# Chunk inputs loaded two periods ahead, a gate of three engine passes, a reordered first chunk, and the first pair moved on two queues

## The diff under test

The load of chunk c's r, k and w is issued at `between(c - 2, 0.56)` and no longer at `between(c - 1, 0.45)`. The first MLP's gate was three passes on ACT and a maximum on DVE; it is now relu(h/2 + 1/2) and a square on ACT, and min(., 1) with max(h, .) in one DVE instruction. The copy of the transposed keys on ACT stands before the step's gate and no longer behind it. For the chunks of the raw tiles the products r*k*u go to `x_new` and no longer over r, so they don't wait for the queries. The first chunk's scores no longer wait for the copy of the transposed keys, and its last pair is moved by one DMA on SP and one on ACT's queue, ahead of most weight slots on SP.

```diff
--- before.py
+++ after.py
@@ -157,7 +157,6 @@
         restart = sb("restart", [P, NJ, CW], BF16)
         ones_bd = sb("ones_bd", [P, P], F32R)
         minus_one = sb("minus_one", [P, 1])
-        one = sb("one", [P, 1])
         one_half = sb("one_half", [P, 1])
 
 
@@ -268,7 +267,6 @@
 
             h_done = sem("h_done")
             half_done = sem("half_done")
-            rest_done = sem("rest_done")
             square_done = sem("square_done")
             sigmoid_done = sem("sigmoid_done")
             h_free = sem("h_free")
@@ -312,6 +310,10 @@
 
                 return acc_ps[0] if c == 0 else x_ps[0]
 
+            def part_rk(c):
+
+                return x_new[:, :, :].rearrange("p j c -> p (j c)") if tile_of[c].raw else part_r(c % 2)
+
             def x_result(c):
 
                 t = tile_of[c]
@@ -349,7 +351,7 @@
                             wait(sp, down_done, last1 * FS + n - FS + 1)
                         sp.dma_start(w_raw[:, n % FS, :], weights_in[n]).then_inc(w_loaded[n % FS], 16)
 
-                    def move_last_pair(c):
+                    def move_last_pair(c, halves=HEADS):
 
                         t = tile_of[c]
                         if t.raw:
@@ -357,7 +359,7 @@
                         else:
                             wait(sp, x_hi_done, c + 1 - raw_chunks)
                             wait(sp, x_lo_done, c + 1 - raw_chunks)
-                        for rows in HEADS:
+                        for rows in halves:
                             src, dst = slice(rows.start, rows.start + D), slice(rows.start + D, rows.stop)
                             if t.raw:
                                 x = x_raw[t.index % 2]
@@ -398,7 +400,7 @@
 
                     due = by_step(("v", lambda c: FINISH[c - 2] + 1, range(2, CHUNKS)),
                                   ("move", lambda c: FINISH[c] + 2, range(1, CHUNKS)),
-                                  ("rkw", lambda c: between(c - 1, 0.45), range(3, CHUNKS)))
+                                  ("rkw", lambda c: between(c - 2, 0.56), range(3, CHUNKS)))
 
                     if chunked:
                         sp.dma_start(rkw[0][:, 2 * NT:RKW], rkw_in[0, :, 2 * NT:RKW]).then_inc(first_w_loaded, 16)
@@ -406,15 +408,15 @@
                         sp.dma_start(u_col[:, :, 0], u_in).then_inc(u_loaded, 16)
                         sp.dma_start(rkw[1][:, :], rkw_in[1]).then_inc(rkw_loaded[1], 16)
                         sp.dma_start(vv[0][:, :], v_in[0]).then_inc(v_loaded[0], 16)
-                        for n in range(4):
+                        for n in range(5):
                             load_slot(n)
-                        sp.dma_start(vv[1][:, :], v_in[1]).then_inc(v_loaded[1], 16)
-                        for n in range(4, FS):
+                        move_last_pair(0, HEADS[:1])
+                        for n in range(5, FS):
                             load_slot(n)
-                            if n == 7:
+                            if n == 6:
+                                sp.dma_start(vv[1][:, :], v_in[1]).then_inc(v_loaded[1], 16)
+                            if n == 8:
                                 load_rkw(2)
-                            if n == 9:
-                                move_last_pair(0)
                     else:
                         for n in range(FS):
                             load_slot(n)
@@ -466,17 +468,20 @@
 
                         b = c % 2
                         wait_inputs(pool, c)
-                        wait(pool, r_dec_done, c + 1)
-                        nc.gpsimd.tensor_tensor(part_r(b), part_r(b), part_k(b), ALU.mult).then_inc(rk_done, 1)
+                        if tile_of[c].raw:
+                            wait(pool, rk_lo_done, c)
+                        else:
+                            wait(pool, r_dec_done, c + 1)
+                        nc.gpsimd.tensor_tensor(part_rk(c), part_r(b), part_k(b), ALU.mult).then_inc(rk_done, 1)
                         wait(pool, u_loaded, 16)
                         wait(pool, rk_done, c + 1)
-                        nc.gpsimd.tensor_tensor(pairs(part_r(b)), pairs(part_r(b)), u_col[:, :, :].to_broadcast([P, NJ, C]), ALU.mult
+                        nc.gpsimd.tensor_tensor(pairs(part_rk(c)), pairs(part_rk(c)), u_col[:, :, :].to_broadcast([P, NJ, C]), ALU.mult
                                                 ).then_inc(urk_done, 1)
 
                     def products_lo(c):
                         wait(pool, rk_hi_done, c + 1)
                         wait(pool, dg_done, c)
-                        nc.gpsimd.tensor_tensor(rk_lo[:, :], part_r(c % 2), rk_hi[:, :].bitcast(F32), ALU.subtract
+                        nc.gpsimd.tensor_tensor(rk_lo[:, :], part_rk(c), rk_hi[:, :].bitcast(F32), ALU.subtract
                                                 ).then_inc(rk_lo_done, 1)
 
                     def add_range(c):
@@ -573,7 +578,7 @@
                     def products_hi(c):
                         wait(act, urk_done, c + 1)
                         wait(act, dg_done, c)
-                        nc.scalar.activation(rk_hi[:, :], part_r(c % 2), ACT.Copy).then_inc(rk_hi_done, 1)
+                        nc.scalar.activation(rk_hi[:, :], part_rk(c), ACT.Copy).then_inc(rk_hi_done, 1)
 
                     def natural_keys(c):
                         wait(act, tk_done, kept(c) + 1)
@@ -613,9 +618,7 @@
                             wait(act, h_free, s - 1)
                             nc.scalar.activation(to, h, ACT.Relu, bias=one_half[:, :], scale=0.5).then_inc(half_done, 1)
                             wait(act, half_done, s + 1)
-                            nc.scalar.activation(to, to, ACT.Relu, bias=one[:, :], scale=-1.0).then_inc(rest_done, 1)
-                            wait(act, rest_done, s + 1)
-                            nc.scalar.activation(to, to, ACT.Square, bias=one[:, :], scale=-1.0).then_inc(square_done, 1)
+                            nc.scalar.activation(to, to, ACT.Square).then_inc(square_done, 1)
                         else:
                             wait(act, g_lo_done, split(s) - 1)
                             nc.scalar.activation(act_r[:, f % 2, :], h, ACT.Sigmoid, scale=1.702).then_inc(sigmoid_done, 1)
@@ -625,13 +628,17 @@
                                   ("range", lambda c: FINISH[c - 1] + 1, range(1, CHUNKS)),
                                   ("natural", lambda c: between(c, 0.19) + 1, [c for c in range(1, CHUNKS) if keeps(c)]))
 
-                    act.wait_ge(biases, 3) if chunked else None
+                    act.wait_ge(biases, 2) if chunked else None
                     if chunked:
                         act.wait_ge(blocks, 3)
                         nc.scalar.activation(ones_bd[:, :], diag_y[:, 0:P], ACT.Copy).then_inc(ones_made, 1)
                         take_range(0)
+                        natural_keys(0)
                         products_hi(0)
-                        natural_keys(0)
+                        wait(act, x_new_ready, 1)
+                        rows = HEADS[1]
+                        act.dma_start(x_raw[0][rows.start + D:rows.stop, 0:KC, :],
+                                      x_raw[0][rows.start:rows.start + D, KC, :]).then_inc(x_moved, 16)
                     else:
                         split_x_hi(FIRST)
                         for n in range(CPT):
@@ -645,6 +652,10 @@
                                 high_part(s - 1, tiles[t.index - 1], FS - 1)
                             if f == 2 and t.index > 0:
                                 read_acc(tiles[t.index - 1])
+                            if chunked:
+                                for stage, c in due.get(s, ()):
+                                    if stage == "natural":
+                                        natural_keys(c)
                             gate(s, t, f)
                             if chunked:
                                 for stage, c in due.get(s, ()):
@@ -654,8 +665,6 @@
                                         products_hi(c)
                                     elif stage == "range":
                                         take_range(c)
-                                    elif stage == "natural":
-                                        natural_keys(c)
                             for n in hi_slots.get(s, ()):
                                 split_hi(n)
                             if f == 6 and t.index + 1 in loads:
@@ -723,6 +732,7 @@
                         wait(dve, diag_ready, c + 1)
                         wait(dve, x_hi_done, c - raw_chunks)
                         wait(dve, x_lo_done, c - raw_chunks)
+                        wait(dve, rk_lo_done, min(c, raw_chunks))
                         wait(dve, x_checked, c)
                         nc.vector.tensor_tensor(x_result(c), pairs(y_bank[:, :]), pairs(diag_y[:, :]),
                                                 ALU.add).then_inc(x_new_ready, 1)
@@ -776,7 +786,8 @@
```

(7 more changed lines are left out.)

## The computation

```python
def _attn_ref(r, k, v, w, u):
    for t in range(S):                                   # B, H, S, D = 4, 8, 768, 48
        cur = np.einsum('bhd,bhe->bhde', u[None] * kt, vt)
        y[:, :, t] = np.einsum('bhd,bhde->bhe', rt, state + cur)
        state = wt[:, :, :, None] * state + np.einsum('bhd,bhe->bhde', kt, vt)

def _moe_ref(x, w_in, w_out):                            # x [3072, 384], w_in [384, 2048]
    h = x @ w_in
    g = np.where(h >= 1, h, np.where(h <= -1, 0.0, (h + 1) ** 2 / 4))
    return g @ w_out

def _moe2_ref(x, w_in, w_out):
    h = x @ w_in
    return (h * (1.0 / (1.0 + np.exp(-1.702 * h)))) @ w_out
```

## Baseline

| | before |
|---|---|
| median of three runs | 1041.41 us |
| the profiled execution's own time | 1037.29 us |
| its span | 1033.3 us |
| PE busy | 947.2 us (92%) |
| ACT busy | 550.0 us (53%) |
| DVE busy | 510.9 us (49%) |
| POOL busy | 189.0 us (18%) |
| granted TensorE clock, mean | 0.988 |

### One profiled run, no edit

One profiled execution on the slowest core, in us unless ns is written; L12 is line 12 of the kernel. 1 busy time (PEld: TensorE's weight loads), 2 busy tenths in 40 slices (PEclk: granted clock), 3 DMA queues, 4 the chain that ended last, 5 costly groups with the idle time before them and its releaser, 6 DMA issues.

```text
span 1033.3 us, 17345 instructions
## 1 busy us (share of the span) xinstructions
PE 947.2 (92%) x6530; PEld 911.3 (88%) x6530; DVE 510.9 (49%) x849; ACT 550.0 (53%) x1105; POOL 189.0 (18%) x173
## 2 busy tenths in 40 slices
PE   3888887888898998989999999999999999999997
PEld 2888776878788887888889999999999999999997
DVE  4456665555555555555554476343434343434332
ACT  1887655565665566665666796333334333333332
POOL 4344432223222222223221022000000000000000
PEclk9999999999999999999999999999999999999999
DMA  9321212212122121122120343010101010101000
GB/s 339 114 64 56 63 56 71 76 57 70 58 80 83 60 78 56 56 78 76 36 79 9 108 122 108 1 46 1 46 1 48 1 46 1 47 1 47 5 20 25
DMA packets 37719, 61.68 MB, mean 60 GB/s; under 512 B 3136, under 2 KB 26368, under 8 KB 37632
## 3 DMA queue, kind: packets, MB, share of 16 engines
q1 hardware_dynamic: 37632, 60.53, 18.3%
HBM read 48.82 MB, written 9.44 MB: 56 GB/s over the span
## 4 chain that ended last, share of the span: by engine, by line
PE 58%; ACT 12%; DVE 11%; DMA 8%; issue 8%; SPq 2%; POOL 0%; DVEq 0%; ACTq 0%; POOLq 0%
PE acc L990 25%; PE hid L965 25%; DMA rkw<-in_rkw 8%; DVE suffix L682 2%; SPq L367 2%; DVE a_sb L718 2%; ACT act_c L616 2%; PE att L937 2%; PE att L931 2%; DVE act_r L779 2%; ACT g_hi L597 2%; ACT act_c L614 2%; DVE x_r L733 1%; ACT squares L566 1%; ACT rk_hi L576 1%
## 5 line engine op out<-in xcount | busy, mean ns | idle before, releaser
L965 PE MATMUL hid<-x_r,w_hi 128*128 128x384 f32 (+1 forms) x1536 | 380.1, 330 | 14.3 <-DVE act_r L779 14.3
L965 PEld LDWEIGHTS hid<-x_r,w_hi 128*128 128x128 f32 x1536 | 271.6, 188 | 21.0 <-DVE act_r L779 12.3
L990 PE MATMUL acc<-g_hi,w_hi 128*128 128x384 f32 (+1 forms) x768 | 256.9, 334 | 6.8 <-DVE g_lo L788 3.9
L990 PE MATMUL acc<-g_lo,w_hi 128*128 128x384 f32 (+1 forms) x768 | 252.3, 328 | 0.0
L990 PE MATMUL acc<-g_hi,w_raw_r 128*128 128x384 f32 (+1 forms) x768 | 252.2, 328 | 0.0
L965 PE MATMUL hid<-x_r,w_raw_r 128*128 128x384 f32 (+1 forms) x768 | 252.0, 328 | 0.0
L788 DVE TENSOR_TENSOR g_lo<-act_r,g_hi 128x384 fp32r<-128x384 f32 (+1 forms) x256 | 166.7, 651 | 170.6 <-ACT g_hi L597 170.6
L597 ACT ACTIVATE g_hi<-act_r 128x384 fp32r<-128x384 f32 (+1 forms) x256 | 130.4, 509 | 225.1 <-DVE act_r L779 150.2
L621 ACT ACTIVATE act_r<-hid 128x384 f32<-128x384 f32 x128 | 63.0, 492 | 178.6 <-PE hid L965 178.6
L990 PEld LDWEIGHTS acc<-g_hi,w_hi 128*128 128x128 f32 x768 | 144.9, 189 | 12.9 <-DVE g_lo L788 4.9
L782 DVE TENSOR_TENSOR act_r<-hid,act_r 128x384 f32<-128x384 f32 x128 | 71.3, 557 | 163.1 <-ACT act_r L621 163.0
(11 more groups left out here) (82 smaller groups left out, 758.0 us busy)
## 6 DMA issues: line engine op xcount, KB each, us to landing
rkw<-in_rkw SPq DMA_DIRECT2D x23, 770.5 KB, 4.4
vv<-in_v SPq DMA_DIRECT2D x24, 512.0 KB, 3.9
w_raw<-in_weights SPq DMA_DIRECT2D x32, 384.0 KB, 4.7
x_scratch<-acc_out SPq DMA_DIRECT2D x24, 192.0 KB, 2.5
rkw<-x_scratch SPq DMA_DIRECT2D x24, 192.0 KB, 3.5
out<-acc_out SPq DMA_DIRECT2D x7, 576.0 KB, 3.3
x_r<-x_r SPq DMA_DIRECT2D x44, 48.0 KB, 2.2
out<-acc_out SPq DMA_DIRECT2D x3, 192.0 KB, 1.9
```

Of the source, the lines that this page charges most:

```text
L965: last = nc.tensor.matmul(h, w, x[:, kc, part, 0:t.width], start=kc == 0 and n == 0, stop=kc == KC - 1 and n == 2)
L990: last = nc.tensor.matmul(acc, w, g[:, f % WR, 0:t.width], start=f == 0 and n == 0, stop=f == FS - 1 and n == 2)
```

## On the chip

The edit saved 6.5% of the run time.

The kernel after takes 972.82 us (median of 4 runs, 972.59 to 972.94), the kernel before on the same chip 1040.63 us (1036.55 to 1041.86): ratio 0.9348, 95% interval 0.9327 to 0.937.

The account below looks back on a forecast made before the run. The first 590 us were taken as bound by PE plus what the elementwise engines' in-order queues hold back. Gains of 25, 12 and 3 us summed to 40 us, or 1001 us, range 990 to 1016 us.

Parts of the forecast that it names:

- the late load held the loop: First 590 us: the suffix scan lost 65.7 us in 20 waits to the r, k, w load, MLP gates behind it.
- some 9 us of PE's 33.9 idle us: 200 to 560 us: PE idle time expected to stay, as result, state and scores remain a loop between engines.
- 12 us for 25 to 200 us: Narrow tiles: 12 of PE's 26.3 idle us won, helped by the dropped ACT pass and earlier key copy.
- 34.5 for 25: 200 to 560 us: 25 us of PE's 33.9 idle us forecast as won, with the load issued a period earlier.
- PE can win back no more than its own idle time: Cap on the gain: 33.9 us in 200 to 560 us, 26.3 in 25 to 200, 17.9 in the first 25.
- nothing taken for the clock: 25 to 200 us: PE's clock was 0.95, and no gain was counted for it.
- the start: First 25 us: products run beside the queries and the last pair moves ahead of the weights, 3 us won.
- the second MLP: 473 us on PE nearly without a gap, expected not to move.
- DVE's min-max instruction: New gate instruction on DVE: reads the same two operands and should cost what the maximum did.
- The feared hold: SP queue: early load waits for POOL's low product, holding each move 1 us or more; about 1050 us, slower 0.02.

## Afterwards

### Why the prediction fell short: the gate was given nothing in the wide tiles, and PE's gain was capped at its idle time

**The main cause.** The 68 us come mainly from two parts that add up. The load of r, k and w, one chunk period earlier and alone, took the kernel before from 1038.96 to 1004.33 us (34.6 us): DVE no longer waits for it ahead of the masked diagonal and the gates that PE needs. The gate with one ACT pass fewer, alone, took it to 1015.43 us (23.5 us): the new state, which PE's scores wait for, comes sooner through ACT's list. Both together gave 60.9 us (979.53 against 1040.47), and the rest of the change accounts for the last 6.7 us.

**Right: the late load held the loop.** The prediction said that DVE's suffix scan waited for the load (65.7 us in 20 waits) and that the MLP gates stood behind it. DVE's wait fell to 2.0 us, and with the load put back late in the changed kernel it came back to 71.4 us and the time to 1015.39 us, 42.6 us above the kernel after. One reading was off: the old load stood behind the moves of the chunk two before it, and not behind the preceding chunk's result (moves issued at 331.01 and 331.65 us, load at 332.41 us, scan at 336.91 us). The wait is the same either way.

**Wrong: the forecast left some 9 us of PE's 33.9 idle us in 200 to 560 us, for result, state and scores.** The loop exists, and for the load alone the size was about right: 12.5 us of idle were left in the wide tiles (those of 384 columns). But 2.4 us are left in the whole change, for the gate opens that loop too. The prediction credited the gate only in the narrow tiles; in the wide ones it took 12.6 us (403.9 to 391.3 us, gate alone), and PE's wait for the state there fell from 9.7 to 1.6 us. ACT was busy for only 224 of 360 us there. That slack isn't where it is needed: at the end of a chunk one step's list on ACT holds the gate, the split of x, the split of the products and two range sums, and the state that PE's scores wait for stands behind them through DVE. A third ACT pass put into the changed kernel with nobody reading its result cost 10.1 us (982.94 against 972.82) and raised PE's wait for the state in the wide tiles from 1.6 to 8.4 us. With the old gate put back the wide tiles took 9.9 us more, with the unread pass 6.7, though it puts back only 524 of the 708 ns that the old gate has more. So in the wide tiles it is nearly all room in ACT's list. In the raw tiles the unread pass brought back 2.0 of 6.3 us; how the rest divides between ACT time that it didn't put back and the shorter way from matmul to min-max stays open.

**Wrong in size: 12 us for 25 to 200 us, about the raw and the 256-column tiles.** They gave 27.2 us (9.2 and 18.0), of which 16.9 us are PE idle time and 10.3 us PE busy time. The load alone gave 10.7 us, all in the 256-column tiles, the gate alone 7.7 us in the raw ones and 3.2 us in those of 256. This is the largest miss of the sum: 15 us, against 9.5 us in the wide tiles (34.5 for 25).

**Wrong as a rule: "PE can win back no more than its own idle time", with nothing taken for the clock.** Idle time fell by 49.6 us, and PE's busy time by another 14.8 us with the same 6530 matmuls. The mean granted clock rose from 0.988 to 0.996. What that is worth can only be estimated. If PE had work whenever the clock was low, it is at most 0.012 x 1033.3 = 12.4 us before less 0.004 x 968.9 = 3.9 us after, 8.5 us. By two executions of the kernel before alone, with spans of 1042.8 us at 0.976 and 1033.0 us at 0.991, it is about 5 us. Two stretches of 10 us of the kernel before and one of the kernel after follow (length; busy us of PE, its weight loads, DVE, ACT and POOL; then the granted clock, the DMA share and GB/s):

```profile
170.00:180.00 10.00, 6.50 (x56) 5.77 (x57) 7.08 (x12) 3.60 (x8) 1.39 (x2) 0.83 0.11 46
190.00:200.00 10.00, 8.32 (x62) 7.57 (x64) 5.13 (x10) 3.73 (x9) 1.19 (x1) 0.83 0.27 89
```

```profile
120.00:130.00 10.00, 6.75 (x46) 5.94 (x46) 6.52 (x10) 5.10 (x13) 5.30 (x5) 0.83 0.27 90
```

Between 90 and 200 us the kernel before has five such stretches under 1.00 (0.83, 0.95, 0.88, 0.83, 0.83) and the kernel after, between 30 and 190 us, this one. In the first and the third of the rows shown PE is without work for a third of the time; a mean of 0.83 means that the clock stood at the lower of its two levels, 1.2 and 2.4 GHz, for a third of the 10 us. The Trainium skill, TensorE: Matmul & The Clock Gate, What's actually happening, says that the chip sets this clock by how busy PE has been. The trace agrees only in the large: with PE idle for 26.3 of the 175 us from 25 to 200 us the clock was 0.95, and with 12.8 us idle it was 0.99. Stage by stage, in one profiled execution each, it doesn't follow the sum of the idle time. In the 256-column tiles PE was idle for 21.8 us at 0.96 in the kernel before and for 17.3 us at 0.93 with the new gate alone; with both main parts it was idle for 10.9 us at 0.95, in the kernel after for 10.8 us at 0.98. The busy time fell by 6.5 us in the wide tiles too, at a clock of 1.00 in both kernels (373.5 to 367.0 us), and what these are stays open.

**Right: the start and the second MLP.** The start was put at 3 us and gave 4.5. Everything from 560 us on was expected to stay, as the second MLP. In the kernel before it still held 65 us of the first MLP, but PE was idle for only 0.5 us of them; the second MLP itself went from 407.9 to 409.7 us. DVE's min-max instruction was expected to cost what the maximum did: 470 ns against 473.

**The feared hold didn't come.** The prediction saw the early load ahead of the moves on the one SP queue, waiting there for POOL's low product. In the trace of the kernel after each load from 58 us on stands right behind two moves (moves at 287.71 us, load at 289.12 us), and SP waited for the low product once, 2.5 us, against 4.4 us before. The price put on it doesn't add up either: 24 holds of 1 us with the gain lost would be 1065 us, and 1050 had been named.

**Left open.** The earlier copy of the keys and the changes to the first chunk were not run one by one. Together they are worth 6.7 us on top of the early load and the new gate (6.3 us by the spans, of which 4.0 us in the start and 3.0 us in the 256-column tiles); with the late load they were worth nothing that shows (1015.39 against 1015.43 us).

### What to carry to other kernels

An engine that takes its list strictly in order is priced by its fullest step, and not by its busy share over a stretch: look for the step where the side work piles up and follow what stands behind it to the bottleneck engine. Price a change of several parts wait by wait on the bottleneck engine: the waits for the masked diagonal (9.9 us), the state (9.7 us) and the gate (7.8 us) all stood in the kernel before, the early load took the first and the third, the shorter gate the second, and the two gains added up. The idle time of the matmul engine isn't the ceiling of the gain: 14.8 of the 64.4 us of span came out of its busy time, in part, by estimate, through a higher granted clock.

### What the runs showed of the hardware

The ACT pass got shorter beyond the one that went. A square or relu from SBUF to SBUF on 128x384 takes 617 ns with the bias in a tile and a scale of -1, and 525 ns with neither; on 128x256 it is 509 against 418 ns, on 128x128 402 against 310. That is 92 ns at each width, over 160 steps 14.7 us of ACT's time beside the pass itself. The Trainium skill, ScalarE: Activation LUTs, What ACT_TABLE_LOAD costs, puts about 93 ns on each bias or scale that is read from a tile; the trace agrees with it in size, though here the scale changed along with the bias and no run separates them.
